# Attention on one Trainium2 core: bias tables kept for all head pairs, and the split of the first dense weights spread over four head pairs

## The diff under test

All four pairs of tables of the eight heads are kept in SBUF, over the space of tables that only the other (wide) branch of the program uses. GpSimd makes tables for pairs 0 to 3 only, and waits for no reader. The split of the first 128x4096 weights is cut in 24 pieces of 171 columns instead of six of 683, one in each step of pairs 4 to 7. The turns (transposes) of Q and K stay as they were.

```diff
-    bias = [[place(f"bias{i}{h}", [P, TC], F32) for h in range(2)] for i in range(2)]
+    tables_at = top[0]
+    bias = [[place(f"bias{i}{h}", [P, TC], F32) for h in range(2)] for i in range(H // 2)]
+    tables_end = top[0]
+    top[0] = tables_at
     wrel_i = place("wrel_i", [P, WIDE], I32)
...
+    top[0] = max(top[0], tables_end)
     end_attention = top[0]
...
-    def first_piece(n):
-        size = -(-8 * 512 // NT)
-        return slice(n * size, min((n + 1) * size, 8 * 512))
+    PIECE_FROM = PAIRS // 2
+    PIECES = (PAIRS - PIECE_FROM) * NT
+    def first_piece(i):
+        size = -(-8 * 512 // PIECES)
+        return slice(i * size, min((i + 1) * size, 8 * 512))
...
         def bias_table(g, h):
-            if g >= 2:
-                pool.wait_ge(biased, 2 * NT * (g - 1))
-            g_.tensor_scalar(bias[g % 2][h][:, :], dist[:, :], slopes[:, 2 * g + h:2 * g + h + 1], 1.0,
+            g_.tensor_scalar(bias[g][h][:, :], dist[:, :], slopes[:, 2 * g + h:2 * g + h + 1], 1.0,
...
-            if n in BIAS_AT and not last:
+            if n in BIAS_AT and g + 1 < H // 2:
                 bias_table(g + 1, BIAS_AT[n])
-            if last and n < NT:
-                src, hi, lo = (... [:, first_piece(n)] for x in (raw0, w_hi[0], w_lo[0]))
-                pool.wait_ge(piece_hi, n + 1)
+            if g >= PIECE_FROM and n < NT:
+                i = (g - PIECE_FROM) * NT + n
+                src, hi, lo = (... [:, first_piece(i)] for x in (raw0, w_hi[0], w_lo[0]))
+                pool.wait_ge(piece_hi, i + 1)
                 x = g_.tensor_tensor(lo, src, hi.bitcast(F32), ALU.subtract)
-                if n == NT - 1:
+                if i == PIECES - 1:
                     x.then_inc(w_split, 1)
...
-            if last and n < NT:
-                if n == 0:
+            if g >= PIECE_FROM and n < NT:
+                i = (g - PIECE_FROM) * NT + n
+                if i == 0:
                     act.wait_ge(w_in[0], 32)
-                src, hi = (... [:, first_piece(n)] for x in (raw0, w_hi[0]))
+                src, hi = (... [:, first_piece(i)] for x in (raw0, w_hi[0]))
                 a_.activation(hi, src, ACT.Copy).then_inc(piece_hi, 1)
...
-                    dve.wait_ge(bias_set, 2 * (g + 1))
+                    dve.wait_ge(bias_set, 2 * min(g + 1, H // 2))
...
-                                            bias[g % 2][h][:, table(n)], -SCALE, 3e38, ALU.add, ALU.min,
+                                            bias[g % (H // 2)][h][:, table(n)], -SCALE, 3e38, ALU.add, ALU.min,
```

More of the change, by code:

```diff
@@ L544, in body @@
                 near_copy(g + 1)
-            if n in BIAS_AT and not last:
+            if n in BIAS_AT and g + 1 < H // 2:
                 bias_table(g + 1, BIAS_AT[n])
-            if last and n < NT:
-                src, hi, lo = (x[:, :, :].rearrange("p a c -> p (a c)")[:, first_piece(n)] for x in (raw0, w_hi[0], w_lo[0]))
-                pool.wait_ge(piece_hi, n + 1)
+            if g >= PIECE_FROM and n < NT:
+                i = (g - PIECE_FROM) * NT + n
+                src, hi, lo = (x[:, :, :].rearrange("p a c -> p (a c)")[:, first_piece(i)] for x in (raw0, w_hi[0], w_lo[0]))
+                pool.wait_ge(piece_hi, i + 1)
                 x = g_.tensor_tensor(lo, src, hi.bitcast(F32), ALU.subtract)
-                if n == NT - 1:
+                if i == PIECES - 1:
                     x.then_inc(w_split, 1)
@@ L670, in body @@
                 a_.activation(p_t[:, at % 2, 0:cols], ps[:, 4, 0:cols], ACT.Copy).then_inc(p_copied, 1)
-            if last and n < NT:
-                if n == 0:
+            if g >= PIECE_FROM and n < NT:
+                i = (g - PIECE_FROM) * NT + n
+                if i == 0:
                     act.wait_ge(w_in[0], 32)
-                src, hi = (x[:, :, :].rearrange("p a c -> p (a c)")[:, first_piece(n)] for x in (raw0, w_hi[0]))
+                src, hi = (x[:, :, :].rearrange("p a c -> p (a c)")[:, first_piece(i)] for x in (raw0, w_hi[0]))
                 a_.activation(hi, src, ACT.Copy).then_inc(piece_hi, 1)
```

## What the kernel has to compute

```python
# B=2, H=8, S=768, D=64; n_global=8, n_local=96
scores = scale * q @ k.T
dist = np.where(is_global & ~is_local, n_local, abs(rel))
slopes = 2.0 ** (-8.0 * (np.arange(H) + 1) / H)        # one slope for each head, the same in both batches
scores = where(keep, scores - slopes[:, None, None] * dist, -1e9)
a = exp(scores - max);  a /= sum(a) + 1e-9
x = (a @ v) as [1536, 512]
for e in range(4):                                     # dense experts
    out += p[:, e:e+1] * (relu(x @ w1[e]) @ w2[e])
# then 8 routed experts, one for each token, gated
...
```

## Where the time went without the edit

| | before |
|---|---|
| time, median of 3 (range) | 921.22 us (920.15 to 922.74) |
| profiled execution, its own time | 919.16 us |
| its span | 917.5 us |
| TensorE busy | 856.0 us, 93% of the span |
| VectorE, ScalarE, GpSimd busy | 39%, 29%, 24% |
| last pair of heads, first score to last output column | about 110.2 to 132.5 us |
| ScalarE's last exponential of attention ends | 124.5 us |
| GpSimd's last scaling of attention ends | 128.3 us |
| first dense matmul starts | 135.4 us |
| ScalarE copy of 128x1024 float32, mean (L752) | 1051 ns |
| GpSimd subtraction of 128x4096, mean (L588) | 9084 ns |

### Profiler output for the unedited kernel

How to read it: one execution, slowest core, us unless ns; L and a number is a source line. 1 busy time by engine, 2 the same in 40 slices (tenths; PEclk the granted TensorE clock), 3 DMA queues, 4 the chain that set the end, 5 groups by cost and what they waited for, 6 DMA issues and landing times.

```text
span 917.5 us, 13953 instructions
## 1 busy us (share of the span) xinstructions
PE 856.0 (93%) x4577; PEld 723.0 (79%) x4578; DVE 360.8 (39%) x920; ACT 270.6 (29%) x604; POOL 223.3 (24%) x216
## 2 busy tenths in 40 slices
PE   4999869999999999999999999999884999999996
PEld 2555549899899998998989989989773778777775
DVE  6566642222222222222222222225554524444861
ACT  3677751111011011110111101112211544545752
POOL 4455586014023032041050050061341001011010
PEclk9999979999999999999999999999996999999999
DMA  9444419924106006006000004000051616355831
GB/s 226 102 103 97 99 53 367 370 77 165 65 0 211 19 0 230 0 0 230 0 0 0 0 22 161 0 1 36 24 207 70 215 48 219 107 184 184 296 123 45
DMA packets 89941, 99.86 MB, mean 109 GB/s; under 512 B 53102, under 2 KB 53102, under 8 KB 89904
## 3 DMA queue, kind: packets, MB, share of 16 engines
q1 hardware_dynamic: 85216, 88.35, 29.9%
q0 software_dynamic: 2240, 6.58, 1.8%
q10 hardware_dynamic: 2448, 4.49, 1.6%
HBM read 66.94 MB, written 33.26 MB: 109 GB/s over the span
## 4 chain that ended last, share of the span: by engine, by line
PE 82%; DVE 6%; ACT 4%; issue 3%; ACTq 2%; POOL 1%; DMA 1%; SPq 0%; DVEq 0%; POOLq 0%
PE ps L1249 29%; PE ps L1261 29%; PE ps L1362 9%; PE ps L1350 5%; PE ps L1152 3%; ACT w_hi L752 2%; PE ps L1136 2%; PE ps L1176 1%; PE ps L1162 1%; PE ps L1297 1%; PE ps L1339 1%; DVE sc L914 1%; PE ps L1333 1%; POOL w_lo L550 1%; DVE q_t L865 1%
## 5 line engine op out<-in xcount | busy, mean ns | idle before, releaser
L1249 PE MATMUL ps<-xt,w_hi 128*128 (+1 forms) x1024 | 264.5, 339 | 9.9 <-DVE ht_lo L994 6.0
L1249 PEld LDWEIGHTS ps<-xt,w_hi 128*128 128x128 f32 x1024 | 188.4, 191 | 13.1 <-DVE ht_lo L994 6.6
L715 ACT ACTIVATE ht_hi<-ps 128x384 fp32r<-128x384 f32 x128 | 62.7, 492 | 440.3 <-PE ps L1249 440.3
L1249 PE MATMUL ps<-xt,w_lo 128*128 (+1 forms) x512 | 173.2, 338 | 0.0
L1261 PE MATMUL ps<-w_hi,ht_hi 128*128 128x512 f32 x384 | 151.1, 393 | 0.0
L1261 PE MATMUL ps<-w_hi,ht_lo 128*128 128x512 f32 x384 | 150.2, 391 | 0.0
L1261 PE MATMUL ps<-w_lo,ht_hi 128*128 128x512 f32 x384 | 150.0, 391 | 0.0
L994 DVE SCALAR_TENSOR_TENSOR ht_lo<-ps,ht_hi 128x384 fp32r<-128x384 f32 x128 | 71.1, 557 | 193.9 <-ACT ht_hi L715 193.9
L1006 DVE SCALAR_TENSOR_TENSOR y<-ps,pn,y 128x512 f32 (+1 forms) x96 | 72.1, 751 | 183.1 <-PE ps L1261 183.1
L586 POOL TENSOR_SCALAR w_hi<-raw 128x4096 fp32r<-128x4096 f32 x7 | 25.4, 3633 | 319.2 <-PE ps L1261 314.9
L1249 PEld LDWEIGHTS ps<-xt,w_lo 128*128 128x128 f32 x512 | 97.6, 191 | 0.0
(11 more groups left out here) (150 smaller groups left out, 1012.2 us busy)
## 6 DMA issues: line engine op xcount, KB each, us to landing
raw<-in_moe_w_dram SPq DMA_DIRECT2D x48, 1024.0 KB, 7.0
sorted_x<-fill SPq DMA_DIRECT2D x8, 3096.0 KB, 17.0
xs<-sorted_x ACTq DMA_DIRECT2D x17, 258.0 KB, 2.7
qk<-in_k_dram SPq DMA_DIRECT2D x16, 192.0 KB, 3.0
qk<-in_q_dram SPq DMA_DIRECT2D x16, 192.0 KB, 3.3
v_own<-in_v_dram SPq DMA_DIRECT2D x16, 192.0 KB, 2.6
v_near<-in_v_dram SPq DMA_DIRECT2D x16, 120.0 KB, 2.5
v_near<-in_v_dram SPq DMA_DIRECT2D x16, 40.0 KB, 2.5
```

The costliest lines, as they stand in the source:

```text
L715: a_.activation(ht_hi[:, f, :], ps[:, f % 2, 0:CH], ACT.Relu).then_inc(h_hi, 1)
L1249: last = t_.matmul(ps[:, f % 2, 0:CH], w[hf][:, d, fc], x_flat[:, x], start=(d == 0 and z == 0), stop=(d == DT - 1 and z == 2))
```

## Expected

The prediction took TensorE to bound middle pairs and the six pieces on ScalarE and GpSimd to pace the last pair. Its terms, 5.0 + 0.4 - 1.2 = 4.2 us net, gave 917.0 us, range 914.5 to 920.0.

## On the chip

The kernel needs nearly the same time, 0.36% less.

The changed kernel takes 917.12 us (median of six, 916.9 to 919.4) against 921.09 us (six, 920.15 to 922.74): a ratio of 0.9964, with a 95% interval of 0.9946 to 0.9981. Between the medians that is 4.0 us, or 0.4%, faster; the medians alone give a ratio of 0.9957, inside the interval. The profiled execution took 917.7 us, span 916.0 us.

What follows compares the result with a forecast made beforehand.

Steps and rivals of the forecast that it cites:

- the 5.0 us: End of attention, last pair: gain from smaller pieces, 2.5 us on ScalarE plus 2.5 us from GpSimd's earlier last scaling.
- two halves: Last pair: ScalarE saves about 0.4 us a step, 2.5 us; GpSimd's lag falls from 3.9 to about 1.4 us, another 2.5.
- the clock: Starved stretch at the end of attention: if shorter, it may keep the granted clock up longer, counted as 0.4 us gain.
- ScalarE's half: Last pair: ScalarE saves about 0.4 us a step with pieces of 171 columns, 2.5 us in all.
- The cost of the small pieces: A piece of 171 columns: an estimated 0.36 us on ScalarE and 0.54 us on GpSimd.
- What pairs 4 to 6 pay: 18 steps get a piece; the work fits in free time, but TensorE waits a little each step: 1.2 us charged.
- wait ahead of the first dense matmul: Gap between attention and the dense part: its 2.95 us stay.
- The strongest other side: Pieces in each step's dependent loop: GpSimd's 0.54 us delays all 18 steps, 9.7 us lost, about 925.9 us; slower 0.08.
- The sum: Whole kernel: 5.0 gain plus 0.4 for the clock less 1.2 for pairs 4 to 6, net 4.2 us faster.

## Looking back

### Why the prediction was right

The changed kernel took 917.12 us against 921.09 us for the kernel before, 4.0 us less (ratio 0.9964, 0.9946 to 0.9981); the forecast was 917.0 us. **The main cause of the gain is that GpSimd's large subtractions left the last pair of heads.** There the old kernel gave GpSimd in turn a scaling of probabilities (0.93 us) and a subtraction of 683 columns (1.65 us), 2.5 us a step and in the later steps without a gap, and the dense part had to wait for the last scaling. From the first step's copy to the end of attention the last pair took 21.3 us in each of four traces with the large subtractions in it, and 16.1 us in each of three with quarter pieces: 5.15 us less. One kernel differed from the changed one only in that GpSimd's subtraction stayed in six large pieces in the last pair: it took 21.28 us there and had none of the gain (ratio 0.9996, 0.9978 to 1.0015).

Point by point:

- **Where the 5.0 us come from.** The forecast summed two halves: 2.5 us because ScalarE's shorter steps bring the last exponential sooner, and 2.5 us because GpSimd's last scaling then ends 1.4 us behind it instead of 3.9. In the traces the last exponential came 2.25 us sooner (10.94 us after the pair's first copy instead of 13.19) and the last scaling ended 1.66 us behind it instead of 3.83, 4.4 us in all; the other 0.7 of the 5.15 us lie behind the last scaling (see the clock). So the size was nearly right, but the halves were not independent. With ScalarE's rounding alone spread over four pairs, the last pair still took 21.28 us, though the last exponential came 1.2 us sooner. The other 1.0 us of ScalarE's half came only when GpSimd was relieved. The step to mend is the reading of two busy engines as two costs that add up: ScalarE's 12.77 and GpSimd's 11.94 busy us of 13.20 looked alike, but only GpSimd's work continued to the end, 3.8 us past the last exponential.
- **The cost of the small pieces.** Estimated at 0.54 us on GpSimd and 0.36 us on ScalarE; measured 0.553 and 0.338 us. The Trainium skill, "GPSIMD Engine Reference", in "Elementwise — side-by-side cycle accounting", gives about 2.6 cycles for each element of a two-input operation there, at 1.2 GHz an estimated 2.17 ns; this case agrees, since 683 and 4096 columns take 1.652 and 9.084 us, 2.18 ns for each further column.
- **What pairs 4 to 6 pay.** The forecast charged 1.2 us, for waits of TensorE in each step. No such wait showed: the stretch from the copy of a pair's second step to that of the next pair's first, five of the six steps, took 11.26 us with and without pieces. Only with the tables made as well, or with pieces of 228 columns, did it take 0.16 us more. The whole of pairs 4 to 6 took 41.1 to 42.7 us in four traces without GpSimd pieces there and 42.4 to 42.9 us in four with them, but the 0.6 us between the means is TensorE's wait for the loads of K and those 0.16 us: without the wait the kernel before took 40.7 and 40.9 us and the change 40.8 us twice. Nor did the pieces delay these loads: the load whose wait falls in pair 4 is issued before the first piece, and those whose waits fall in pairs 5 and 6 were issued 11.4 to 12.0 us after the first copy of the pair before with pieces, and 11.5 to 12.0 us without (10.3 and 10.6 us in the one odd trace of the kernel before). So the charge was wrong, and the cost is nothing that eight traces can show.
- **The clock.** The forecast counted 0.4 us for a clock that holds longer. It does hold. (In the page of the kernel before the granted clock is 0.7 in one slice, 115 to 138 us, and 0.6 in one at about 700 us, and not 0.7 in two slices around 130 us as the section on the profile before has it.) In the kernel before it fell from 1.00 (2.4 GHz) to 0.50 (1.2 GHz) at about 125.7 us, after TensorE had been busy 0.7 us of each 2 us; in the changed kernel it fell only at 131 us, after TensorE had stopped at 129.2 us. Two-microsecond windows of the kernel before, then of the change:

```profile
122.00:124.00 2.00, 0.71 (x8) 0.49 (x8) 1.05 (x6) 2.00 (x7) 2.00 (x4) 1.00 0.00 0
124.00:126.00 2.00, 0.73 (x9) 0.49 (x10) 0.56 (x2) 0.97 (x4) 2.00 (x4) 0.92 0.00 0
126.00:128.00 2.00, 2.00 (x12) 1.29 (x12) 0.00 (x0) 0.98 (x2) 2.00 (x3) 0.50 0.01 4
```

```profile
124.00:126.00 2.00, 1.40 (x14) 1.05 (x15) 0.63 (x3) 1.67 (x6) 1.51 (x4) 1.00 0.00 0
...
128.00:130.00 2.00, 1.09 (x16) 0.61 (x12) 0.29 (x2) 0.97 (x2) 0.00 (x0) 1.00 0.04 8
130.00:132.00 2.00, 0.00 (x0) 0.00 (x0) 0.32 (x1) 0.00 (x0) 1.62 (x1) 0.77 0.33 29
```

  From the last scaling to the end of attention the change takes 3.53 us and the kernel before 4.26, which is 0.7 of the 5.15 us; the last four transposes there took 0.64 us at the full clock and 1.11 us at half. But this is given back behind it. From the end of attention to the end of the first 48 dense matmuls the four traces with large subtractions took 13.2 to 13.5 us (mean 13.3) and the three with quarter pieces 13.7 to 14.5 us (mean 14.2), 0.9 us more. Of that 0.4 us is a longer wait ahead of the first dense matmul (2.6 to 2.8 us, then 2.9 to 3.2 us), which the forecast took as unchanged; it was 3.0 us also with no piece in the last pair. What made it longer stays open. The other 0.5 us are the 48 matmuls (mean 10.6, then 11.1 us), of which 12 to 16 start at 0.50 in the four traces and 14, 19 and 19 in the three. Here from the kernel before, and from the second trace of the change:

```profile
135.37 10.40 PE ps L1249 x48
```

```profile
132.04 11.32 PE ps L1256 x48
```

  Over all eight traces the time of the 48 goes with that number: 10.1 us with 11, 10.4 to 10.6 us with 12 to 14, 10.9 us with 16, 11.3 us with 19. Whether the higher numbers belong to the change or to chance three traces do not settle. So the two effects together brought about nothing, and not 0.4 us. The Trainium skill, "TensorE: Matmul & The Clock Gate", in "What's actually happening", says that the throttled state is the default and activity releases it. The traces agree: in all eight, 11 to 19 of the first 48 dense matmuls behind the gap start at 0.50 before the clock comes back.
- **The strongest other side** was that the small pieces delay every middle step by 0.54 us and lose 9.7 us. It fell: in pairs 4 to 6 of the kernel before GpSimd sat idle for 0.3 to 2.4 us ahead of every tile's scaling, and the pieces went into that.
- **The sum.** Forecast 5.0 + 0.4 - 1.2 = 4.2 us. Measured 5.15 us in the last pair, 0.9 us given back around the first dense matmuls (14.2 against 13.3), and nothing in pairs 4 to 6: 4.3 us, and 4.0 between the medians (1.7 to 5.0 by the interval of the ratio). That the net came out so close is in part luck: a charge of 1.2 us for the middle pairs, which do not pay it, stood where the give-back of 0.9 us was not foreseen.

The kept tables are no part of the gain: alone they left the time as it was (ratio 0.9998, 0.9981 to 1.0016), and the spread without them gave as much as both, as far as the times tell (0.9957, 0.9937 to 0.9976), with the same 16.14 us in the last pair. With 18 larger pieces and none in the last pair the last pair fell by another 0.5 us only, and its chain of waits goes through TensorE's own matmuls up to the last two steps: the next bound there is the work of attention itself.

The first two traces alone would have told this wrongly. Their spans differ by 1.5 us, because the traced execution of the kernel before had a quick first load (2.7 us against 3.6 to 3.7 us in seven other traces) and shorter middle pairs; traced once more, the two kernels differed by 5.3 us. The stretch that the change acts on showed the same 5.15 us both times.

### What to carry to other kernels

When filler work shares the last iterations of a pipeline with work on the way to the end, look for the engine whose queue runs on past the last result of the one before it: here that engine alone set the end, and the second busy engine added nothing until the first was relieved. Spread such work over earlier iterations, in pieces small enough for the idle gaps there. For a change of half a per cent compare the stretch between two fixed events in several traces, not the spans of two.

### What was not expected of the hardware

- Loads move a stretch by more than the pieces put there: pairs 4 to 6 took 41.1 to 42.9 us over eight traces, with the loads of K for them landing 2.6 to 3.5 us after their issue and TensorE waiting 2.7 to 4.1 us for K in all of attention. One first load took 2.68 us where seven took 3.60 to 3.68.
- A stretch kept at full clock was followed by a costlier one: the tail of attention ran 0.7 us faster, and the gap behind it and the next 48 matmuls took 0.9 us more, 0.4 us in the gap and 0.5 us in the matmuls, of which up to 19 instead of up to 16 started at half clock. The cause of the longer gap is not shown.
- The last pair, which waits for no load, repeated within 0.02 us in seven traces: 21.27 to 21.28 us in four, 16.13 to 16.14 us in three.
